# Attention with decay: queries and keys updated by one VectorE instruction per level, the last level's scores copied out by ScalarE, the even scores issued head by head

## The diff under test

Queries and keys of a unit now lie in one buffer `QK`, and `update` is one instruction over both. The last level's scores (width 32) no longer go through `level_scores`: ScalarE copies the two blocks of 32 partitions that belong to it, one copy ahead of the four copies of the next unit's queries and one behind them. Two of ScalarE's steps for `hh` move from the end of a stage to the beginning of the next, between the copies of the keys. The even scores of the next unit are issued in two halves, one head each, the first as soon as that head's queries are copied out, and the three `spare_late` matmuls around the query transposes go. The rest are the semaphore counts that follow from it.

```diff
@@ -129,8 +129,8 @@
         Kr = sb("Kr", [P, 2 * NC, 2, DH])
         Qr = sb("Qr", [P, 2 * NC, 2, DH])
         rr = sb("rr", [P, 2 * NC, 2, DH])
-        KT = [sb(f"KT{i}", [P, 2, S]) for i in both]
-        QT = [sb(f"QT{i}", [P, 2, S]) for i in both]
+        QK = [sb(f"QK{i}", [P, 2, 2, S]) for i in both]
+        QT, KT = ([QK[i][:, x] for i in both] for x in both)
         RT = [sb(f"RT{i}", [P, 2, S]) for i in both]
         E = [None] + [sb(f"E{l}", [P, 2, S >> l]) for l in range(1, LEVELS + 1)]
         Rw = sb("Rw", [P, 2, DH, NCH - 2])
...
@@ -299,7 +300,11 @@
                 step(act.activation(lm, mag, ACT.Ln, bias=bias[:, 1:2]))
                 settle()
                 act.activation(z0, ld, ACT.Exp, scale=-1.0).then_inc(s["z_done"], 1)
+
+            def share_of_sum(u):
                 step(act.activation(hh, lm, ACT.Exp, scale=-1.0, bias=bias[:, 2:3]))
+
+            def share_of_magnitude(u):
                 settle()
                 act.activation(hh, hh, ACT.Copy, scale=-1.0, bias=1.0).then_inc(s["h_done"], 1)
 
...
@@ -350,6 +355,15 @@
                     act.wait_ge(s["states"], u)
                 act.copy(Rw[0:R2, :, :, 1:], E[LEVELS][0:R2, :, None, 1:NCH - 2].to_broadcast([R2, 2, DH, NCH - 3])).then_inc(s["r_wide"], 1)
 
+            def last_scores(u, g):
+
+                if g == 0:
+                    act.wait_ge(s["scored"], score_no(u, LEVELS) + 1)
+                    act.wait_ge(s["evacuated"], evac_no(u, 2))
+                src = score[score_no(u, LEVELS) % 2][:, 0:2 * NC * HALF].rearrange("p (a t) -> p a t", t=HALF)
+                p = CH * g
+                act.copy(AT[u % 2][p:p + HALF, :, HALF:CH], src[p:p + HALF]).then_inc(s["last_out"], 1)
+
             def outputs_out(u, hf):
                 act.wait_ge(s["y_filled"], 2 * u + hf + 1)
                 if u > 1:
...
@@ -360,9 +374,12 @@
             act.wait_ge(s["bias_set"], 1)
             squares(0)
             for t in STAGES:
-                if live(t - 1):
-                    for f in range(4):
-                        keys_out(t - 1, f)
+                for g in both:
+                    if live(t - 1):
+                        for f in both:
+                            keys_out(t - 1, 2 * g + f)
+                    if live(t + 1):
+                        (share_of_sum, share_of_magnitude)[g](t + 1)
                 if live(t + 1):
                     act.preload_act_table_set("trig_and_small")
                     angle(t + 1)
...
@@ -401,9 +418,13 @@
                 if live(t - 1):
                     for hf in both:
                         outputs_out(t - 1, hf)
+                if live(t):
+                    last_scores(t, 0)
                 if live(t + 1):
                     for f in range(4):
                         rows_out("q", QT[(t + 1) % 2], t + 1, f)
+                if live(t):
+                    last_scores(t, 1)
                 if live(t + 2):
                     reciprocals(t + 2)
 
...
@@ -514,10 +535,10 @@
                 settle(e_done[l])
                 dve.wait_ge(s["updated"], update_no(u, l + 1))
                 dve.wait_ge(s["scored"], score_no(u, l + 1) + 1)
-                e = flat(E[l])
                 n = 2 * S // (2 * w)
-                tt(pairs(flat(QT[u % 2]), w, 1), pairs(flat(QT[u % 2]), w, 1), pairs(e, 1, 0).to_broadcast([R2, n, w]), ALU.mult)
-                tt(pairs(flat(KT[i]), w, 0), pairs(flat(KT[i]), w, 0), pairs(e, 1, 1).to_broadcast([R2, n, w]), ALU.mult).then_inc(s["updated"], 1)
+                right_left = bass.AP(QK[i][:, :, :, :].tensor, w, [[4 * S, R2], [2 * S - w, 2], [2 * w, n], [1, w]])
+                e = flat(E[l]).rearrange("r (n x) -> r x n", x=2)[:, :, :, None].to_broadcast([R2, 2, n, w])
+                tt(right_left, right_left, e, ALU.mult).then_inc(s["updated"], 1)
 
             def first_scores(u, odd):
                 n = score_no(u, odd)
...
@@ -530,7 +551,7 @@
             def level_scores(u, l):
                 n, w = score_no(u, l + 1), 1 << l
                 dve.wait_ge(s["scored"], n + 1)
-                dve.wait_ge(s["evacuated"], n)
+                dve.wait_ge(s["evacuated"], evac_no(u, l + 1))
                 m = msk[:, P + (l + 1) * HALF:P + (l + 2) * HALF].rearrange("p (o k w) -> p o k w", o=1, w=w).bitcast(U32)
                 dst = AT[u % 2][:, :, :].rearrange("p a (k two w) -> p a k two w", two=2, w=w)[:, :, :, 1, :]
                 src = score[n % 2][:, 0:2 * NC * HALF].rearrange("p (a k w) -> p a k w", a=2 * NC, w=w)
...
@@ -603,7 +624,6 @@
                     magnitude(t + 2)
                 if L:
                     double(t, 5)
-                    level_scores(t, 5)
                     update(t, 5)
 
         @block.tensor
...
@@ -664,18 +684,24 @@
                 pe.matmul(out[:, 4:6], ones, pt[:, h, 1:2].to_broadcast([P, 2, DH]), start=False, stop=False)
                 pe.matmul(out[:, 5:6], ones, S[:, h, 4:5], start=False, stop=True).then_inc(s["turned"], 1)
 
-            def scores(u, l):
+            def scores(u, l, heads=both):
                 n, i = score_no(u, l), u % 2
-                if n >= 2:
-                    pe.wait_ge(s["evacuated"], n - 1)
-                for h in both:
+                if n >= 2 and heads[0] == 0:
+
+                    u0, l0 = divmod(n - 2, SCORES)
+                    if l0 < LEVELS:
+                        pe.wait_ge(s["evacuated"], evac_no(u0, l0) + 1)
+                    else:
+                        pe.wait_ge(s["last_out"], 2 * u0 + 2)
+                for h in heads:
                     for c in range(NCH):
                         j, g = divmod(c, 2)
                         x = QT[u % 2][0:R2, h, c * CH:(c + 1) * CH]
                         x = pairs(x, 1, l)[:, :, 0] if l < 2 else pairs(x, 1 << (l - 1), 1)
                         a = h * NC + j
                         last = pe.matmul(score[n % 2][CH * g:CH * g + CH, a * HALF:(a + 1) * HALF], KT[i][0:R2, h, c * CH:(c + 1) * CH], x, start=True, stop=True)
-                last.then_inc(s["scored"], 1)
+                if heads[-1] == 1:
+                    last.then_inc(s["scored"], 1)
 
             def increments(u):
                 i = u % 2
...
@@ -694,7 +720,8 @@
             def outputs(u, hf):
                 i = u % 2
                 if hf == 0:
-                    pe.wait_ge(s["evacuated"], score_no(u, LEVELS) + 1)
+                    pe.wait_ge(s["evacuated"], evac_no(u, LEVELS))
+                    pe.wait_ge(s["last_out"], 2 * u + 2)
                     pe.wait_ge(s["states"], u + 1)
                 for j in range(3 * hf, 3 * hf + 3):
                     for h in both:
...
@@ -763,12 +790,11 @@
                 if A2:
                     pe.wait_ge(s["rotated"], 2 * (t + 1) + 2)
                     for f in range(4):
-                        if f == 2:
-                            spare_late(t, 1)
                         rows("q", t + 1, f)
-                    spare_late(t, 2)
+                    pe.wait_ge(s["turn_out"], turn_outs[fill_no["q", t + 1, 1]])
+                    scores(t + 1, 0, (0,))
                     pe.wait_ge(s["turn_out"], turn_outs[fill_no["q", t + 1, 3]])
-                    scores(t + 1, 0)
+                    scores(t + 1, 0, (1,))
 
 
 def experts(nc, sems, arena, weights_in, wg, w1, w2, tri, ident, consts, x_d, xs_d, out):
```

More of the change, by code:

```diff
@@ L161, in attention @@
             summed den_done r_done half_done phase_in phi_done rotated updated evacuated states dve_step
-            scored turned inc_done y_filled tri_set zeros_set zeros_out""".split()
+            scored last_out turned inc_done y_filled tri_set zeros_set zeros_out""".split()
         s = {n: sems.enter_context(nc.semaphore(n)) for n in names}
@@ L184, in attention @@
         score_no = lambda u, l: u * SCORES + l
+        evac_no = lambda u, l: u * LEVELS + l
         UPDATES = LEVELS + 1
```

## The program it belongs to

```python
def _attn_ref(q, k, v, a_re, a_im):
    mag = np.sqrt(a_re * a_re + a_im * a_im)
    scale = np.minimum(mag, 0.999) / (mag + 1e-06)
    a_re_n, a_im_n = (a_re * scale, a_im * scale)
...
    for t in range(S):
        ar, ai = (a_re_n[:, :, t, :, None], a_im_n[:, :, t, :, None])
        new_re = ar * S_re - ai * S_im
        new_im = ar * S_im + ai * S_re
        kv = np.einsum('bhd,bhe->bhde', k[:, :, t], v[:, :, t])
        S_re, S_im = (new_re + kv, new_im)
        y[:, :, t] = np.einsum('bhd,bhde->bhe', q[:, :, t], S_re)
...
    x = _moe_ref(x=x, **moe_kwargs)
    return _moe2_ref(x=x, **moe2_kwargs)
```

## Where the time went without the edit

| What | Value |
|---|---|
| median of 3 runs (lowest, highest) | 1417.28 us (1413.47, 1422.73) |
| profiled execution: its time, its span | 1414.32 us, 1412.4 us |
| mean granted TensorE clock | 0.959 of full |
| one stage of attention (start of L506 at 299.48 us to its next start at 331.00 us) | 31.5 us |
| busy in 300 to 400 us: TensorE, VectorE, ScalarE | 94.20, 97.17, 74.32 us |
| granted clock in 300 to 400 us, in 500 to 600 us | 1.00, 0.73 |
| busy TensorE in 500 to 600 us, where attention ends | 63.11 us |

### One profiled run, no edit

One profiled execution on the slowest core, in us unless ns is written; L12 is line 12 of the kernel. 1 busy time (PEld: TensorE's weight loads), 2 busy tenths in 40 slices (PEclk: granted clock), 3 DMA queues, 4 the chain that ended last, 5 costly groups with the idle time before them and its releaser, 6 DMA issues.

```text
span 1412.4 us, 30697 instructions
## 1 busy us (share of the span) xinstructions
PE 1269.6 (90%) x12910; PEld 1195.8 (85%) x12910; DVE 725.2 (51%) x1181; ACT 639.7 (45%) x1193; POOL 181.9 (13%) x188
## 2 busy tenths in 40 slices
PE   2899999999999986499999999999999499999996
PEld 2788888888888876399999999999999399999996
DVE  3799999999999984511212112121203244444442
ACT  7677777777777631422222222222222144444442
POOL 1000000000000000021223131323224111111111
PEclk9799999999999996599999999999999699999998
DMA  6235445544555345400101010000001233333333
GB/s 111 49 110 132 119 123 151 153 135 120 136 136 156 116 162 205 157 1 17 34 1 35 1 34 1 34 7 12 12 7 62 62 125 126 131 130 127 126 132 108
DMA packets 198744, 126.94 MB, mean 90 GB/s; under 512 B 159436, under 2 KB 178675, under 8 KB 198624
## 3 DMA queue, kind: packets, MB, share of 16 engines
q1 hardware_dynamic: 194272, 115.72, 28.3%
q0 software_dynamic: 4352, 9.47, 1.9%
HBM read 73.04 MB, written 53.70 MB: 90 GB/s over the span
## 4 chain that ended last, share of the span: by engine, by line
PE 53%; POOL 2%; DVE 1%; issue 1%; DMA 1%; ACT 1%; POOLq 0%; ACTq 0%
PE m_a L1238 11%; PE m_b L1238 11%; PE e_y L1348 9%; PE e_h L1336 9%; PE m_x L1248 9%; DVE WL L1092 1%; POOL pl L1059 1%; POOL meta_scratch L1052 1%; PE e_tr L1322 1%; PE m_tr L1275 1%; DMA xe<-xs_scratch 1%; PE m_tr L1261 1%; PE m_tr L1269 1%; ACT ph L983 0%; PE m_a L1275 0%
## 5 line engine op out<-in xcount | busy, mean ns | idle before, releaser
L1162 DVE TENSOR_TENSOR pr<-asb,m_b 128x384 f32<-128x384 f32 x96 | 53.2, 555 | 374.2 <-ACT asb L977 374.2
L677 PE MATMUL score<-QT,KT 96*64 96x32 f32 x5376 | 186.0, 226 | 22.2 <-DVE KT L520 13.9
L677 PEld LDWEIGHTS score<-QT,KT 96*64 96x64 f32 x5376 | 174.1, 141 | 35.1 <-DVE KT L520 17.1
L977 ACT COPY asb<-m_a 128x384 f32<-128x384 f32 x96 | 46.1, 481 | 300.0 <-PE m_b L1238 300.0
L1059 POOL TENSOR_TENSOR pl<-pr,ph 128x384 fp32r<-128x384 f32 x96 | 96.6, 1007 | 380.5 <-ACT ph L983 380.3
L1336 PE MATMUL e_h<-xeh,early 128*128 128x512 f32 x384 | 120.8, 393 | 1.6 <-DVE xel L1198 1.6
L1209 DVE SCALAR_TENSOR_TENSOR hl<-e_h,hh 128x512 fp32r<-128x512 f32 x64 | 44.3, 692 | 149.6 <-ACT hh L1015 149.6
L1248 PE MATMUL m_x<-WH,ph 128*128 128x384 f32 x288 | 99.3, 345 | 16.3 <-POOL pl L1059 16.3
L1248 PE MATMUL m_x<-WL,ph 128*128 128x384 f32 x288 | 97.1, 337 | 0.0
L1248 PE MATMUL m_x<-WH,pl 128*128 128x384 f32 x288 | 97.0, 337 | 0.0
L1348 PE MATMUL e_y<-w2h,hh 128*128 128x384 f32 x256 | 87.5, 342 | 0.0
(11 more groups left out here) (216 smaller groups left out, 3131.6 us busy)
## 6 DMA issues: line engine op xcount, KB each, us to landing
xs_scratch<-zeros SPq DMA_DIRECT2D x16, 2304.0 KB, 9.3
raw<-w SPq DMA_DIRECT2D x19, 1536.0 KB, 6.9
xe<-xs_scratch SPq DMA_DIRECT2D x9, 768.0 KB, 6.5
raw_re<-a_re SPq DMA_DIRECT2D x32, 144.0 KB, 3.0
raw_im<-a_im SPq DMA_DIRECT2D x32, 144.0 KB, 3.2
raw_k<-k SPq DMA_DIRECT2D x32, 144.0 KB, 3.0
raw_q<-q SPq DMA_DIRECT2D x32, 144.0 KB, 3.4
vB<-v SPq DMA_DIRECT2D x64, 72.0 KB, 2.8
```

Of the source, the lines that this page charges most:

```text
L677: last = pe.matmul(score[n % 2][CH * g:CH * g + CH, a * HALF:(a + 1) * HALF], KT[i][0:R2, h, c * CH:(c + 1) * CH], x, start=True, stop=True)
L977: act.copy(asb[:, f % 2, :], ap_[f % 2][:, 0:TW]).then_inc(s["a_out"], 1)
L1162: dve.tensor_tensor(pr[:, f % 2, :], asb[:, f % 2, :], bp_[f % 2][:, 0:TW], ALU.mult).then_inc(s["prod_done"], 1)
```

## Timing with the edit

New time over old: 0.993, so faster.

| What | Before | After |
|---|---|---|
| median of 12 runs (lowest, highest) | 1417.54 us (1413.15, 1422.73) | 1408.95 us (1398.6, 1412.5) |
| profiled execution: its time, its span | 1414.32, 1412.4 us | 1407.39, 1405.1 us |
| steady stage, from one start of `first_keys` to the next | 31.52 us | 30.75 us |
| busy in the whole span: TensorE, VectorE, ScalarE | 1269.6, 725.2, 639.7 us | 1263.2, 711.4, 655.4 us |
| second and last start of `first_keys` | 77.12, 518.35 us | 80.39, 510.82 us |

The ratio of the two times is 0.993, with an interval from 0.9906 to 0.9955: the median fell by 8.6 us, 0.6%. VectorE lost 13.8 us of work and ScalarE gained 15.7 us.

The account below looks back on a forecast made before the run. The prediction took VectorE to bound the attention, with TensorE nearly as full. The stage end's 0.55 us and the updates' 0.2 us made 0.75 us a stage, times 16 = 12 us: 1417.3 - 12 = 1405 us, between 1397 and 1412.

Parts of the forecast that it names:

- VectorE bounds the attention at 97% busy: In the attention, VectorE is busy for 97 of 100 us and sets the pace, with TensorE nearly as full at 94.
- The end of the stage gives 0.55 us: Before the next unit's keys: even scores begun after two query copies finish near 328.6 instead of 329.1, saving 0.55 us.
- The copy on ScalarE: ScalarE's new copy of the last level falls into a gap ahead of the query copies, costing up to 0.1 us.
- One instruction instead of two saves 0.06 us: In each update, five times a stage, 0.3 us; lost ahead of the fourth level's scores, some 0.2 us remain.
- The sum: Over the attention's 16 units, 0.75 us saved a stage makes 12 us; everything behind the attention only moves forward.
- The way to be slower: Inside the attention the granted clock falls, stretching scores of 1.59 us: about 1430 us; chance 0.06 for slower by over 1%.

## Looking back

### Why the prediction was right, and where a term was off

What made the kernel faster is the end of a stage. There `first_keys`, VectorE's first work on the next unit, waits for that unit's even scores. TensorE starts them 0.63 us earlier than before (0.84 us behind the start of the last query transposes instead of 1.47), because the first head's scores no longer wait for the second head's query copies and two spare matmuls no longer stand ahead of them. With that part alone on the kernel before, a stage took 30.93 us instead of 31.52; with everything but that part it took 31.38; with the whole change 30.75.

**VectorE bounds the attention at 97% busy.** This holds only as a share: VectorE is as busy after the change (97.04 us of the 100 from 300 to 400, 97.17 before). VectorE lost 13.8 us of work in all, and the time fell by 8.6. With the last level's copy put back on VectorE, 0.47 us a stage, the stage stayed at 30.75 us. The prediction did not let the share decide: it asked at each point which wait ended last.

**The end of the stage gives 0.55 us, because the even scores still release VectorE.** The wait was right, the size a little low. From the end of the fourth update to `first_keys` it is 5.30 us instead of 5.94, 0.64 us less, and VectorE still waits 0.42 us there (0.52 before). The copy on ScalarE was said to cost up to 0.1 us; it cost nothing, since the query copies begin 0.57 us after their transposes both before (324.97 to 325.54) and after (322.71 to 323.28).

**One instruction instead of two saves 0.06 us, and only behind the scores of level 3 (the prediction calls them the fourth level's).** Right but for the last level. The two multiplications of an update took 1.73 us from start to the next instruction (0.87 and 0.86), the merged one 1.67. The prediction kept 0.2 us of it a stage, three levels of five; it was 0.13, two levels: with two instructions again, the stage grew from 30.75 to 30.88. The fifth update stands ahead of the wait for the even scores, which swallows its saving, and what was saved ahead of level 3 went into a wait for ScalarE that grew from 0.09 to 0.23 us. The Trainium skill, "Vector Engine (DVE) Microarchitecture Reference", "Measured stream behaviour on trn2", gives 1.0417 ns a column and about 75 ns per instruction once they overlap. The trace agrees with the first (768 more columns, 0.80 us more: 1.04 ns each) and has a little less for the second, 0.06 to 0.07 us.

**The sum: 0.75 us a stage, times 16, is 12 us.** The stage was 0.77 us shorter. That 0.75 came so near is in part luck: the end of the stage gave 0.09 us more than forecast, the updates 0.07 less. The multiplier was off. Sixteen units have 15 distances from one `first_keys` to the next. Fourteen of them are steady and gave 77.12 to 518.35 against 80.39 to 510.82, 10.8 us. The first one is start-up and grew from 34.91 to 36.63 us, and the first `first_keys` came 1.55 us later. Together that is 10.8 - 3.3 = 7.5 us in the two profiled executions, of which 7.3 were left at the end of the span; the medians differ by 8.6. The term that was off is the start-up, which the sum put at nothing: it took the steady stage for all 16 units. The start-up is not all of it, since the medians also mix runs at different clocks of TensorE: in a straight line through the times of each kernel's runs against their mean granted clock, with one slope for all kernels, the time falls by 0.89 us per 0.001 of clock. Read off at a clock of 0.957, by this estimate, the change takes 1407.3 us and the kernel before 1419.5 and 1418.4 us (25 and 12 runs on other occasions), 11 to 12 us more, as 15 stages of 0.77 us would have it.

**The way to be slower: the granted clock falls once the spare matmuls are gone.** It did not in the steady stages: 1.00 from 100 to 500 us, before and after. The risk was real all the same: in the kernel that lacks the same spares and issues both heads' scores together, the clock fell to 0.51 from 495 to 500 us, inside the attention, and that one stage took 33.66 us instead of 31.38; whether the missing spares did it is not shown. In the start-up of the change it stood lower in part: 0.52 instead of 0.99 from 55 to 65 us, and TensorE's two phase sums took from 58.75 to 66.2 us instead of 56.24 to 60.8. Of the 3.3 us by which the second `first_keys` came later, 1.6 cannot come from the missing spares, because they arose by 30 us, ahead of the first instruction that the change touches on TensorE. For the rest it stays open. With the three spares kept in the first three stages that have them the kernel took 1406.32 us (1404.04 to 1408.07), against 1408.95 (1398.6 to 1412.5) for the change without them, which the scatter of single runs covers; the profiles hint at it, the medians do not confirm it.

### What to carry to other kernels

When two engines are both over 90% busy and pass work back and forth, measure the repeating stage between two starts of one instruction and follow the chain between them; work taken from the fuller engine counts only where no wait ends behind it. Here the wait for a buffer of both heads, where the first consumer needs one, was worth 0.6 us a stage, and 0.47 us of work moved to another engine was worth nothing. Filler instructions that fit into a wait are free until the wait is shortened; then they are the next thing in the way. Count how often the steady stage really repeats, and price the start-up by itself. Before two medians that lie under 1% apart are compared, look at the granted clock of their runs.

### What the runs showed of the hardware

The same instructions started at different speeds. Up to the phases of the first unit TensorE's program is the same in both kernels, yet it changed speed at different places (timeline, TensorE). Before:

```profile
22.70 1.38 PE L640 MATMUL turn<-msk,rr 128*96 128x128 f32 x6
23.92 0.61 PE L625 MATMUL y_ps<-msk 128*128 128x128 f32 x4
24.37 0.65 PE L657 MATMUL turn<-arena,msk 128*128 128x288 f32 x2
```

After:

```profile
22.80 1.49 PE L660 MATMUL turn<-msk,rr 128*96 128x128 f32 x6
24.08 1.06 PE L645 MATMUL y_ps<-msk 128*128 128x128 f32 x4
24.93 1.17 PE L677 MATMUL turn<-arena,msk 128*128 128x288 f32 x2
```

The third line takes 0.65 us before and 1.17 us after. The granted clock does not tell the two apart: the profile gives 1.00 for both kernels from 20 to 30 us. The same two matmuls took 1.33 us later in the changed kernel (at 58.75 us), where the granted clock was 0.50. At the same place of the same sequence they took 0.65 us with the last level back on VectorE, 0.92 with both heads together, 0.94 with the spares in the start-up alone, and 1.17 in the other three kernels. The Trainium skill, "TensorE: Matmul & The Clock Gate", Part 1, says that the number of matmuls that run slow at the start of a kernel varies from run to run of the same kernel. Each kernel has one trace here, so that no run shows it for one kernel; between kernels whose TensorE program is the same up to there the traces show such a variation.

The whole times scatter by more than the effect that was measured. In twelve runs of the changed kernel, the two with a mean granted clock of 0.965 and 0.966 took 1398.6 and 1399.41 us, and the ten with 0.952 to 0.958 took 1407.33 to 1412.5 us. Where in these runs the clock was lost is not shown, since only one run of each kernel has a trace. But it accounts for most of the scatter. Less 15 steady stages, the medians of the eight kernels lie from 943 to 950 us; read off at a clock of 0.957 with the slope of 0.89 us per 0.001, the nine sets of runs that list a clock lie from 945.6 to 946.9 us, an estimate from 96 runs. At an equal clock the times thus follow the steady stages. Whether the spare matmuls raise the clock is not settled by this: its means are 0.958 to 0.961 in the sets with them and 0.954 to 0.959 in those without.

In the start-up of the changed kernel (timeline, TensorE) stand two groups of scores, one at each rate:

```profile
44.77 1.59 PE L702 MATMUL score<-QK 96*64 96x32 f32 x48 [1.16 <-DVE QK L511]
48.05 2.77 PE L702 MATMUL score<-QK 96*64 96x32 f32 x48 [1.69 <-DVE AT L548]
```

A group of 48 score matmuls took 1.59 us at a granted clock of 1.00 and 2.77 us at 0.50. Half the clock made it 1.74 times as long, not twice.
